# Reordering VectorE's work between the row maxima of an attention head

### What does this kernel compute?

```python
# q, k, v: (2, 8, 768, 64); centroids: (8, 16, 64)
q_assign = np.argmax(np.einsum('bhsd,hcd->bhsc', q_n, c_n), axis=-1)
k_assign = np.argmax(np.einsum('bhsd,hcd->bhsc', k_n, c_n), axis=-1)
mask = q_assign[:, :, :, None] == k_assign[:, :, None, :]
scores = np.where(mask, scale * np.matmul(q, k.transpose(0, 1, 3, 2)), -1000000000.0)
scores = scores - np.max(scores, axis=-1, keepdims=True)
attn = np.exp(scores)
attn = attn / (np.sum(attn, axis=-1, keepdims=True) + 1e-09)
x = np.matmul(attn, v)                    # (2, 8, 768, 64), then as rows (1536, 512)
h = x @ w_in                              # (1536, 2048)
x = (h / (1.0 + np.exp(-1.702 * h))) @ w_out
# then, for each token, the two best of 8 experts (noisy gate), weighted by a softmax over the two:
#   out += weight * (np.maximum(x @ w1[e], 0.0) @ w2[e])       w1: (8, 512, 1024)
```

### What was edited?

In each head VectorE's order changes. The reciprocals of head n-1 go ahead of the sixth maximum of head n+1 (index 5) and not behind it. The result of head n-1 goes behind the first maximum of head n+2 and not ahead of it. The queries' rows of head n+3 go between the first and the second maximum of head n+2; the keys' rows stay behind the second. On ScalarE the rounding of the head's result goes behind the first exponential of head n+1. No instruction is added or left out.

```diff
--- before.py
+++ after.py
@@ -1448,12 +1448,12 @@
                 exps(n, 10, 11)
                 if n + 3 < HEADS:
                     rows(n + 3, 0)
-                if n:
-                    x_high(n - 1)
                 if n == HEADS - 2:
                     split(0, 0, 1, True)
                 if n + 1 < HEADS:
                     exps(n + 1, 0)
+                if n:
+                    x_high(n - 1)
                 if n + 3 < HEADS:
                     rows(n + 3, 1)
                 if n + 1 < HEADS:
@@ -1753,25 +1753,26 @@
                     row_max(n + 1, 3)
                 if after:
                     row_max(n + 1, 4)
-                    row_max(n + 1, 5)
                 else:
                     for part in range(2):
                         split(0, 1, part)
                 if n:
                     reciprocal(n - 1)
                 if after:
+                    row_max(n + 1, 5)
                     max_to_rows(n + 1, f"max {n + 1}", 0, J)
+                if later:
+                    row_max(n + 2, 0)
                 if n:
                     head_result(n - 1)
-                if later:
-                    row_max(n + 2, 0)
                 if n == HEADS - 2:
                     for part in range(2):
                         split(0, 0, part)
+                if n + 3 < HEADS:
+                    rows(n + 3, 0)
                 if later:
                     row_max(n + 2, 1)
                 if n + 3 < HEADS:
-                    rows(n + 3, 0)
                     rows(n + 3, 1)
 
             first_head()
```

### What does the profiler show before the change?

How to read it: one execution, slowest core, us unless ns; L and a number is a source line. 1 busy time by engine, 2 the same in 40 slices (tenths; PEclk the granted TensorE clock), 3 DMA queues, 4 the chain that set the end, 5 groups by cost and what they waited for, 6 DMA issues and landing times.

```text
span 887.4 us, 13888 instructions
## 1 busy us (share of the span) xinstructions
PE 856.7 (97%) x5041; PEld 672.2 (76%) x5043; DVE 497.3 (56%) x885; ACT 428.6 (48%) x774; POOL 218.0 (25%) x229
## 2 busy tenths in 40 slices
PE   6899999999989999999999999999999999999996
PEld 2566666666647788888887888888888888888885
DVE  5687888888635543646355547644534343534363
ACT  5588878787774222452244424342424342433350
POOL 4255555555560000004200230600000000005062
PEclk7899999999999999999999999999999999999998
DMA  7236565666564422224342361745354443527473
GB/s 182 55 94 179 161 175 124 168 175 174 182 212 127 140 97 92 99 96 164 121 142 95 110 216 48 235 134 183 117 183 138 154 162 111 177 95 277 158 246 140
DMA packets 82775, 131.71 MB, mean 148 GB/s; under 512 B 9530, under 2 KB 44346, under 8 KB 82720
## 3 DMA queue, kind: packets, MB, share of 16 engines
q1 hardware_dynamic: 77792, 116.67, 42.4%
q0 software_dynamic: 4928, 14.35, 4.6%
HBM read 95.41 MB, written 29.39 MB: 141 GB/s over the span
## 4 chain that ended last, share of the span: by engine, by line
PE 76%; DVE 14%; issue 2%; SPq 2%; DMA 2%; ACT 2%; POOL 1%; DVEq 0%; POOLq 0%; ACTq 0%
PE psum L1049 10%; PE psum L1050 10%; PE psum L1051 10%; PE psum L1064 9%; PE psum L1065 9%; PE psum L1066 9%; DVE neg_max L1684 5%; PE psum L911 4%; PE psum L949 3%; DVE kb L1650 2%; PE psum L1062 2%; PE psum L1061 2%; DVE qa L1691 1%; PE psum L1248 1%; PE psum L932 1%
## 5 line engine op out<-in xcount | busy, mean ns | idle before, releaser
L1064 PE MATMUL psum<-down_hi,hid_hi 128*128 128x512 f32 x384 | 151.0, 393 | 1.1 <-DVE hid_lo L1981 1.1
L1065 PE MATMUL psum<-down_lo,hid_hi 128*128 128x512 f32 x384 | 149.8, 390 | 0.0
L1066 PE MATMUL psum<-down_hi,hid_lo 128*128 128x512 f32 x384 | 149.8, 390 | 0.0
L1561 ACT ACTIVATE hid_hi<-psum 128x448 fp32r<-128x448 f32 x64 | 34.8, 543 | 173.5 <-PE psum L1051 173.5
L730 POOL TENSOR_TENSOR pairs<-probs 128x384 f32<-128x384 f32 x96 | 101.0, 1065 | 71.5 <-ACT probs L1345 71.5
L1684 DVE TENSOR_REDUCE neg_max<-psum 128x1 f32<-128x768 f32 x96 | 91.1, 953 | 40.5 <-PE psum L911 40.4
L1719 DVE TENSOR_TENSOR up_lo<-raw,up_hi 128x1024 fp32r<-128x1024 f32 x56 | 68.8, 1228 | 66.7 <-ACT down_hi L1396 66.7
L1345 ACT ACTIVATE probs<-psum 128x384 f32<-128x384 f32 x192 | 86.6, 488 | 32.0 <-PE psum L933 30.3
L2041 DVE SCALAR_TENSOR_TENSOR hid_lo<-psum,hid_hi 128x384 fp32r<-128x384 f32 x64 | 35.6, 557 | 113.0 <-ACT hid_hi L1561 112.9
L1050 PE MATMUL psum<-sx_lo,up_hi 128*128 128x448 f32 x256 | 93.5, 365 | 0.0
L1049 PE MATMUL psum<-sx_hi,up_hi 128*128 128x448 f32 x256 | 93.5, 365 | 0.0
(11 more groups left out here) (233 smaller groups left out, 1543.1 us busy)
## 6 DMA issues: line engine op xcount, KB each, us to landing
raw<-in_moe_w SPq DMA_DIRECT2D x64, 512.0 KB, 4.4
raw<-in_moe_w_in SPq DMA_DIRECT2D x24, 512.0 KB, 3.5
raw<-in_moe_w_out SPq DMA_DIRECT2D x24, 512.0 KB, 4.9
slot_x<-zeros SPq DMA_DIRECT2D x7, 1024.0 KB, 6.3
slot_rows<-slot_x SPq DMA_DIRECT2D x8, 768.0 KB, 6.8
raw_q<-in_q SPq DMA_DIRECT2D x30, 192.0 KB, 3.4
raw_k<-in_k SPq DMA_DIRECT2D x30, 192.0 KB, 3.8
slot_y<-y_sb SPq DMA_DIRECT2D x7, 768.0 KB, 3.6
```

Source lines behind the costliest of these rows:

```text
L1064: mm(dst, hid_hi[:, held, cols], down_hi[:, slot, f % GP], start=(f == 0), stop=False)
L1065: mm(dst, hid_hi[:, held, cols], down_lo[:, slot, f % GP], start=False, stop=False)
L1066: return mm(dst, hid_lo[:, held, cols], down_hi[:, slot, f % GP], start=False, stop=(f == pieces - 1))
```

### How long did it take before?

| | |
|---|---|
| median of three runs | 889.49 us (887.23 to 891.31) |
| profiled execution | 889.56 us, span 887.4 us |
| TensorE busy | 856.7 us (97%) |
| VectorE busy | 497.3 us (56%) |
| ScalarE busy | 428.6 us (48%) |
| GpSimd busy | 218.0 us (25%) |
| row maxima (L1684) | 96 of 953 ns, 91.1 us; idle before them 40.5 us, for TensorE's scores (L911) 40.4 |
| chain that ended last | TensorE 76%, VectorE 14%; row maxima 5%, rows of the keys (kb, L1650) 2% |

### Faster or slower?

The edit cost 0.84% of the run time.

The changed kernel took 896.39 us (median of 6; 892.92 to 898.54), the kernel before 888.66 us beside it (887.13 to 891.31): 1.0084 times as long, 95% interval 1.0066 to 1.0101. It is slower by about 7.7 us. The profiled execution has a span of 896.5 us against 887.4; it was the slowest of the six (898.54 us). Each ratio is that of the times of several executions of two kernels.

What follows compares the result with a forecast made beforehand. TensorE was taken as nearly full in the heads, 14.35 of 15 us busy; saving 0.3 to 0.45 us a head over 12 to 13 heads, 4 to 6 us, gave 885.2 us, between 881.3 and 889.4.

Steps and rivals of the forecast that it cites:

- its sum: Attention heads: a net 0.3 to 0.45 us saved a head, times 12 to 13 heads, is 4 to 6 us.
- VectorE's idle time is filled, so TensorE waits less for the maxima: Attention heads: result and queries' rows fill VectorE's idle time, so it runs up to 0.8 us ahead.
- the rounding of the result "with slack": ScalarE in each head: rounding the result later costs it some 0.25 us of waiting, with slack.
- durations taken from the old places: VectorE in each head: result 0.62 us; reciprocals fill another idle 0.7 us, already in the wait for turned maxima.
- contention only for the queries' rows: VectorE in each head: queries' rows beside more GpSimd work may take 1.5 us instead of 1.17.
- The gain that was forecast: TensorE in the heads: part of its standing still for VectorE's maxima, 5.4 us in twelve heads, can be won.
- 0.3 to 0.45 us a head: Attention heads: the net time saved in each of 12 to 13 heads.
- The way to the other side that the prediction named: Heads: queries' rows slow beside GpSimd, late second maximum costs TensorE 0.2 us a head more than saved; about 892 us.

### Why was the prediction wrong?

The prediction was 885.2 us, a gain of 4.3 us (its sum said 4 to 6), from the step "VectorE's idle time is filled, so TensorE waits less for the maxima". The kernel became slower by 7.7 us, 0.84%.

**The main cause: a later result of a head delays the loads that stand behind its stores in SyncE's queue.** The queue issues eight stores of the result, then four loads of raw rows and two loads of the copy of queries and keys from which a later head's clusters are found, 0.63 us apart; TensorE can't go on with its head before that copy has landed. The change made the result later, so the loads were later, so the heads were longer: 15.11 us each instead of 14.57 in the profiled executions. When only the load of that copy was put ahead of the stores, with every compute engine's order as changed, the kernel took 891.51 us instead of 896.39, a ratio to the kernel before of 1.0028 instead of 1.0084. The same move in the kernel before gave 0.9995, so it is no improvement of its own: by this pair some 5 us of the 7.7 are the queue's. With the four loads of raw rows moved as well, the changed kernel took 891.71 us and the kernel before 886.86, 4.85 us apart; by this pair it is some 3 us. So the queue has 3 to 5 us of the loss, and the rest is below.

**How the sizes fit.** On average over eleven turns of the loop in the changed kernel it takes 16.97 us from the product that uses the loaded copy to the first store of the result that stands before the next such load, and 13.11 us more until that load has landed: 30.1 us for two heads. In the kernel before it was 15.92 and 12.89 us, 28.8 us. The loop grew by 1.3 us, a slack of about 0.3 us (see below) took part of it, and the other 1 us is what each two heads grew by: the product of the sixteenth head's clusters came 161.0 us after that of the fifth in the kernel before and 166.8 us in the changed one, 5.8 us in eleven heads. TensorE's waits say the same: from 50 to 225 us it stood still 5.8 us for maxima and the copy in the kernel before and 11.0 us in the changed one. The profiled executions are 9.1 us apart and not 7.7. Of these, 1.5 us were lost before the second head's turned maxima, where TensorE's granted clock stayed at 0.50, the lower of its two levels, until about 36 us instead of 29; with all loads first it was back at 1.00 by 26 us with the change and without it, so nothing here shows that the change lengthens it. About 2 us were lost behind the heads.

**The step that failed first: the rounding of the result "with slack".** The prediction followed VectorE, TensorE and GpSimd and let the result, once it left the head, go out for nothing. The kernel before was already close to the edge. These lines of its chain of waits were there to be read (start us, duration us, what; L535 a store of the result, L520 a load of the copy):

```profile
204.90 0.55 SPq L535
...
212.49 0.59 SPq L520
...
213.12 5.38 DMA stacked<-in_k
```

and TensorE took that load up at 218.63 us after waiting 0.37 us for it. By the landing times in the trace, that copy and the ten before it had landed 0.13 to 1.03 us ahead of their use, 0.42 us on average, and 0.13 us is what it comes to where TensorE waits. So the slack was about 0.3 us for two heads, and the loop grew by 1.3 us. In the changed kernel all eleven are used within 0.34 us of landing. SyncE, whose issues do not count as busy time, had 14 transfers to issue between a result and the copy. The late rounding was never put back alone, so its own part is not known; what failed is that the result's way out was taken as free.

**The second step that failed: durations taken from the old places.** The sum gave the reciprocals (0.55 us before) no price of their own, took the result at its old 0.62 us and saw contention only for the queries' rows (1.17 us, feared 1.5). It was the other way round: these rows took 1.01 us, and the reciprocals went up to 1.34 us and the result to a median of 1.38 us, since each now starts together with a pair sum of GpSimd. That is 1.55 us a head. The keys' rows gave half of it back, 1.00 us instead of 1.76, since the pair sum that they had run beside had moved on; so VectorE is busy for 12.0 us more in all, and not for 20. The Trainium skill, "SBUF — State Buffer", section "SBUF: two separate sides", says that a VectorE operation with two SBUF inputs and a GpSimd operation that reads SBUF lock the shared ports for a whole instruction and the loser blocks; the trace agrees in kind, with 1.34 us against 0.55 us for the same reciprocals beside and apart from GpSimd's sums, and they end 0.41 us after the sum beside them. Moving the reciprocals alone cost 0.18% (interval -0.01 to 0.38), all of the rest of the change without them 0.25% (0.08 to 0.43), and both 0.84%. They don't add up; the likely reading is that each first uses up what slack the loop and the maxima have, which was not tried by itself.

**The gain that was forecast.** TensorE's waits for a maximum ahead of scores fell from 5.4 us to 0.9 in the changed kernel, but only since TensorE was late for another reason. With all loads ahead of the stores they were 3.0 us, and 2.8 us more stood ahead of the turning of the six maxima, behind the late reciprocals: 5.8 us, where the kernel before with the same loads first had 4.5. So the price of VectorE's order was moved to other maxima, and none of it was saved. The forecast "0.3 to 0.45 us a head" did not come: with the loads out of the way, a head took 14.57 us with the change and 14.43 without it.

**The way to the other side that the prediction named** (a slow operation on the queries' rows and a late second maximum, about 892 us) had the side and not the cause. The second maximum did come late where nothing else held TensorE (0.35 us in one head with all loads ahead), but it is a small part.

**What is left.** With all loads ahead of the stores the changed kernel took 891.71 us and the kernel before, with the same queue, 886.86. In their profiled executions, 3.5 us apart, the feed-forward part starts 1.3 us later (260.6 against 259.3 us), a cost of the new order in the heads themselves, and its span of first-layer products is 2.3 us longer (269.8 against 267.5). The latter stands behind the heads in every profiled kernel that has the result behind the next maximum: from the start of the feed-forward part to the end they took 627.6 to 627.9 us, the others 625.0 to 626.4, and TensorE waits 2.7 to 3.0 us for its hidden pieces from 258 to 305 us, in the others 0.6 to 1.7. It is likely the same queue once more, since the next weights and the last results stand behind the stores of a late result, 1.1 us later against the turned maxima; but that it would vanish if those weights too were loaded first was not tried, and its cause stays open.

### What carries over to other kernels?

When a result is moved later on its engine, follow it to its store, and through the queue of that store to every load behind it: stores and loads on one queue tie a late output to the next inputs. Read the chain of waits for loops that span two or three iterations; where a load lands within a few tenths of a microsecond of its use, there is no slack to spend, however idle the issuing engine looks. And price a moved operation in its new neighbourhood, by what GpSimd does at that moment, not by its duration in the old place. Before two profiled executions are compared from end to end, compare their starts.

### What did the runs show of the hardware?

- The reciprocals, on 128 x 384 elements with two inputs in SBUF, took 0.55 us on VectorE alone and 1.34 us when they began 0.08 us after one of GpSimd's pair sums. The result took 0.62 us when it began 0.30 us ahead of a pair sum, and 1.45 us when both began within 0.02 us.
- Stores of a head's result cost SyncE's queue 0.63 us each to issue, so that eight of them hold back whatever comes next by 5 us. The Trainium skill, "DMA: Bandwidth & Descriptors", section "Rules for kernel authors", says that spreading transfers over several issuing engines saves only the sequencer's issue time. No run here issued them elsewhere; the measured 5 us say that this time can be what counts.
- TensorE's clock at the start differs between executions. In the stretch from 25 to 30 us, after it had been busy for 4.75 us or more of the 5 us before at 0.50 in each, it was granted 0.62 in the kernel before, 0.50 in the changed kernel and 1.00 in the changed kernel with all loads first; the second head's turned maxima followed at 40.13, 41.68 and 38.91 us.
